# The lower half of each expert's first product with the rows stationary, split in two parts, and turned by transposes

## The edit

For hidden columns 0 to 511 of an expert, the turned rows `x_hi`, `x_lo` are now stationary and the weights move: 12 float32r matmuls of 128x512 (`x_hi` with `w1_hi`, `x_hi` with the low part, `x_lo` with `w1_hi`) into the bank that later takes the second product. ScalarE copies that result to `h_rows`, and TensorE turns it by four transposes into the bank where the relu reads it. Columns 512 to 1023 are computed as before, and the transposes stand in the middle of them. ScalarE rounds the lower half of the next expert's `w1` into `w1_hi` in two pieces, and the rows into `x_hi`; VectorE subtracts both. The low part of the weights is written over the raw ones. `res` has two places in place of four, and the one-hot `chosen` and `ht_x` have other places. ScalarE's loop over experts is written out. New semaphores are left out below.

```diff
--- before.py
+++ after.py
@@ -221,19 +221,26 @@
         dm.close()
         features_memory.close()
 
+        with ExitStack() as low:
+            w1_low_more = sb("w1_low_more", [P, XB - 2, DT, F2], F32R, low)
         w1_more = sb("w1_more", [P, XB - 2, DT, F2])
         w2_hi, w2_lo = sb("w2_hi", [P, FT2, DM], F32R), sb("w2_lo", [P, FT2, DM], F32R)
         xst = sb("xst", [P, 2, DM])
         ht_hi, ht_lo = sb("ht_hi", [P, F2], F32R), sb("ht_lo", [P, F2], F32R)
-        ht_x = sb("ht_x", [P, F2])
-        sb("rest_of_dense_memory", [P, 2 * DT * N + (16 + TT) * CH - (2 * FT2 * DM + (XB - 2) * DT * F2 + 2 * DM + 3 * F2)])
-
+        w1_hi = sb("w1_hi", [P, DT, F2 // 2], F32R)
+        x_hi, x_lo = sb("x_hi", [P, DM], F32R), sb("x_lo", [P, DM], F32R)
+
+        with ExitStack() as low:
+            w1_low_raw = sb("w1_low_raw", [P, 2, DT, F2], F32R, low)
         w1_raw = sb("w1_raw", [P, 2, DT, F2])
         w2_raw = sb("w2_raw", [P, 2, FT2, DM])
         w1_of = [w1_raw[:, 0], w1_raw[:, 1]] + [w1_more[:, b] for b in range(XB - 2)]
+        w1_low = [w1_low_raw[:, 0], w1_low_raw[:, 1]] + [w1_low_more[:, b] for b in range(XB - 2)]
+        ht_x = w1_more[:, 0, 0, :]
         y = sb("y", [P, NT, ROW])
         xs = sb("xs", [P, XB, ROW])
-        res = raw_rows[:].rearrange("p a b d -> p (a b) d")
+        res = raw_rows[:, 0]
+        h_rows = raw_rows[:, 1, 0, :]
         r8 = lambda name, dt=F32: sb(name, [P, NT, E], dt)
         r1 = lambda name, dt=F32: sb(name, [P, NT], dt)
         logits = sb("logits", [P, NT, E + 1])
@@ -262,7 +269,7 @@
         last_turn_ps = (turn_ps, h_ps[0], h_ps[1], acc_ps[0])
         rank_ps = logit_ps[:, 64:64 + (NT + 1) * E].rearrange("p (t e) -> p t e", e=E)
         xst_ps, ht_ps, moe_ps = bank[0:2], [bank[2:4], bank[4:6]], bank[6:8]
-        chosen = ht_x[:, 0:TT * P].rearrange("p (t s) -> p t s", s=P)
+        chosen = h_rows.rearrange("p (t s) -> p t s", s=P)
         early_rows = xs[:, XB - 1, :]
 
         gate_all = w2_raw[:, 1].rearrange("p n d -> p (n d)")
@@ -905,17 +915,42 @@
                     if (f + 1) % (FT2 // PIECES) == 0:
                         last.then_inc(second_done, 1)
 
+            def first_rows_product(b, s):
+
+                k_ = 0
+                low = w1_low[b][:, :, 0:F2 // 2]
+                for x, w in ((x_hi, w1_hi), (x_hi, low), (x_lo, w1_hi)):
+                    for d in range(DT):
+                        last = pe.matmul(moe_ps[s][:], x[:, d * P:(d + 1) * P], w[:, d, :], start=(k_ == 0), stop=(k_ == 3 * DT - 1))
+                        k_ += 1
+                last.then_inc(rows_done, 1)
+
+            def turn_hidden(n, s):
+
+                pe.wait_ge(h_rows_ready, n + 1)
+                for j in range(FT2 // 2):
+                    last = pe.transpose(ht_ps[s][0][:, j * P:(j + 1) * P], h_rows[:, j * P:(j + 1) * P], ident)
+                last.then_inc(first_done, 1)
+
             def expert(n, it, b):
                 s = b % 2
                 pe.wait_ge(xst_ready, n + 3)
                 pe.wait_ge(w1_in[b], 16 * it + 16)
-                for last in first_product(b, xst[:, s, :], ht_ps[s]):
-                    last.then_inc(first_done, 1)
+                pe.wait_ge(x_lo_ready, n + 1)
+                pe.wait_ge(w1_lo_ready, 2 * n + 2)
+                pe.wait_ge(moe_free, n + 1)
+                first_rows_product(b, s)
+                for f in range(FT2 // 2, FT2):
+                    if f == 3 * FT2 // 4:
+                        turn_hidden(n, s)
+                    for d in range(DT):
+                        last = pe.matmul(ht_ps[s][1][:, f % 4 * P:(f % 4 + 1) * P], w1_of[b][:, d, f * P:(f + 1) * P],
+                                         xst[:, s, d * P:(d + 1) * P], start=(d == 0), stop=(d == DT - 1))
+                last.then_inc(first_done, 1)
 
                 turn_rows(n + 1, it + (b + 1) // XB, (b + 1) % XB)
                 pe.wait_ge(low_dve, LOW_DVE * n + LOW_DVE)
                 pe.wait_ge(low_pool, n + 1)
-                pe.wait_ge(moe_free, n + 1)
                 second_product(n, s)
 
             def first_rows():
@@ -1129,6 +1164,19 @@
             def turned_rows(n, s):
                 act.wait_ge(xst_full, n + 1)
                 act.copy(xst[:, s, :], xst_ps[s][:]).then_inc(xst_ready, 1)
+                act.copy(x_hi[:], xst_ps[s][:]).then_inc(x_hi_ready, 1)
+
+            def high_first(n):
+                act.wait_ge(w1_in[n % XB], 16 * (n // XB) + 16)
+                if n:
+                    act.wait_ge(rows_done, n)
+                for k in (0, 1):
+                    dims = slice(k * DT // 2, (k + 1) * DT // 2)
+                    act.copy(w1_hi[:, dims, :], w1_of[n % XB][:, dims, 0:F2 // 2]).then_inc(w1_hi_ready, 1)
+
+            def hidden_rows(n, s):
+                act.wait_ge(rows_done, n + 1)
+                act.copy(h_rows, moe_ps[s][:]).then_inc(h_rows_ready, 1)
 
             def high_hidden(n, s, h):
                 act.wait_ge(first_done, 2 * n + h + 1)
@@ -1136,6 +1184,9 @@
 
             def expert(n, turn, s, more=True):
 
+                hidden_rows(n, s)
+                if more:
+                    high_first(n + 1)
                 for h in (0, 1):
                     high_hidden(n, s, h)
                 if more:
@@ -1146,12 +1197,10 @@
             act.wait_ge(early_in, 16 * FT)
             for k in range(PIECES):
                 high_second(0, 0, 0, k)
+            high_first(0)
             turned_rows(0, 0)
-            with act.Fori(0, E // 2 - 1) as i:
-                for s in (0, 1):
-                    expert(2 * i + s, i, s)
-            expert(E - 2, E // 2 - 1, 0)
-            expert(E - 1, E // 2 - 1, 1, more=False)
+            for n in range(E):
+                expert(n, n // 2, n % 2, more=n + 1 < E)
 
             act.wait_ge(plan_ready, 1)
             count = act.value_load(n_extra[0:1, 0:1], min_val=0, max_val=XTRA)
@@ -1454,8 +1503,21 @@
             dve.tensor_copy(n_extra[:], xend[:, E - 1:E]).then_inc(plan_ready, 1)
 
 
+            def low_first(n):
+
+                for k in (0, 1):
+                    dims = slice(k * DT // 2, (k + 1) * DT // 2)
+                    dve.wait_ge(w1_hi_ready, 2 * n + k + 1)
+                    dve.tensor_tensor(w1_low[n % XB][:, dims, 0:F2 // 2], w1_of[n % XB][:, dims, 0:F2 // 2],
+                                      w1_hi[:, dims, :].bitcast(F32), ALU.subtract).then_inc(w1_lo_ready, 1)
+
+            def low_rows_of(n):
+                dve.wait_ge(xst_ready, n + 3)
+                dve.wait_ge(x_hi_ready, n + 1)
+                dve.tensor_tensor(x_lo[:], xst[:, n % 2, :], x_hi[:].bitcast(F32), ALU.subtract).then_inc(x_lo_ready, 1)
+
             def finish(b):
-                return dve.scalar_tensor_tensor(res[:, b, :], moe_ps[b % 2][:], xs[:, b, DM:DM + 1], xs[:, b, 0:DM],
+                return dve.scalar_tensor_tensor(res[:, b % 2, :], moe_ps[b % 2][:], xs[:, b, DM:DM + 1], xs[:, b, 0:DM],
                                                 ALU.mult, ALU.add)
 
             def low_hidden(n, s, h):
@@ -1464,20 +1526,25 @@
                 dve.scalar_tensor_tensor(ht_lo[:, half], ht_ps[s][h][:], 0.0, ht_hi[:, half].bitcast(F32),
                                          ALU.max, ALU.subtract).then_inc(relu_ready, 1)
 
+            low_first(0)
+            low_rows_of(0)
             dve.wait_ge(rows_out, 16 * NT)
             for k in range(1, PIECES):
                 low_second(0, 0, k)
             for n in range(E):
 
                 s, b = n % 2, n % XB
+                if n + 1 < E:
+                    low_first(n + 1)
                 for h in (0, 1):
                     low_hidden(n, s, h)
                 if n + 1 < E:
+                    low_rows_of(n + 1)
                     for k in range(1, PIECES - 1):
                         low_second(n + 1, 1 - s, k)
                 dve.wait_ge(second_done, PIECES * n + PIECES)
-                if n >= XB:
-                    dve.wait_ge(res_out[b], 16 * (n // XB))
+                if n >= 2:
+                    dve.wait_ge(res_out[(n - 2) % XB], 16 * ((n - 2) // XB + 1))
                 if n == 0:
                     dve.wait_ge(xs_in[0], 16)
                 finish(b).then_inc(moe_free, 1)
```

More of the change, by code:

```diff
@@ L315, in build @@
         xst_full, xst_ready, first_done = sem("xst_full"), sem("xst_ready"), sem("first_done")
+        w1_hi_ready, w1_lo_ready, x_hi_ready, x_lo_ready = (
+            sem("w1_hi_ready"), sem("w1_lo_ready"), sem("x_hi_ready"), sem("x_lo_ready"))
+        rows_done, h_rows_ready = sem("rows_done"), sem("h_rows_ready")
         w2_hi_ready, low_dve, low_pool = sem("w2_hi_ready"), sem("low_dve"), sem("low_pool")
@@ L1611, in scatter @@
                 return pool.indirect_dma_start(
-                    out, bass.IndirectOffsetOnAxis(xs[:, b, DM + 1:DM + 2].bitcast(U32), 0), res[:, b, :], None,
+                    out, bass.IndirectOffsetOnAxis(xs[:, b, DM + 1:DM + 2].bitcast(U32), 0), res[:, b % 2, :], None,
```

## The program it belongs to

```python
def _moe2_ref(x, w_skip, w_gate, w1, w2):       # x (1536, 512), w1 (8, 512, 1024), w2 (8, 1024, 512)
    do_compute = x @ w_skip > 0
    out = x.copy()
    xc = x[do_compute]
    logits = xc @ w_gate
    e_idx = np.argmax(logits, axis=1)
    # gate_w: the softmax of the logits at e_idx
    for e in range(8):
        mask = e_idx == e
        h = np.maximum(xc[mask] @ w1[e], 0.0)            # the first product
        y[mask] = gate_w[mask, None] * (h @ w2[e])       # the second product
    out[do_compute] = xc + y
    return out
```

## Baseline

| | us |
|---|---|
| median of three runs | 659.47 |
| lowest and highest | 658.98, 659.99 |
| the profiled execution's own time | 659.28 |
| its span in the profile | 657.4 |
| TensorE busy (matmul) | 634.5 (97%) |
| VectorE busy | 388.8 (59%) |
| ScalarE busy | 370.8 (56%) |
| GpSimd busy | 369.7 (56%) |

### One profiled run, no edit

How to read it: one execution, slowest core, us unless ns; L and a number is a source line. 1 busy time by engine, 2 the same in 40 slices (tenths; PEclk the granted TensorE clock), 3 DMA queues, 4 the chain that set the end, 5 groups by cost and what they waited for, 6 DMA issues and landing times.

```text
span 657.4 us, 11196 instructions
## 1 busy us (share of the span) xinstructions
PE 634.5 (97%) x3479; PEld 563.8 (86%) x3479; DVE 388.8 (59%) x729; ACT 370.8 (56%) x573; POOL 369.7 (56%) x259
## 2 busy tenths in 40 slices
PE   7799999999999999989999999999999989999996
PEld 6688999999999989878888888888888879999995
DVE  6577777686868677443334777336777354554452
ACT  3366777777777789444445665446656352434440
POOL 2456888898989883365555444554445644322321
PEclk9799999999999999999999999999999989999999
DMA  7757787886959653243445444464435575999710
GB/s 168 146 107 163 162 198 162 174 178 151 220 128 234 128 159 90 74 126 119 120 129 159 151 137 156 141 212 132 158 125 165 170 246 201 403 400 369 244 34 24
DMA packets 97980, 111.16 MB, mean 169 GB/s; under 512 B 36867, under 2 KB 63715, under 8 KB 97952
## 3 DMA queue, kind: packets, MB, share of 16 engines
q1 hardware_dynamic: 95390, 105.94, 57.5%
q10 hardware_dynamic: 962, 1.78, 1.3%
q0 software_dynamic: 1600, 3.10, 1.2%
HBM read 76.57 MB, written 13.45 MB: 137 GB/s over the span
## 4 chain that ended last, share of the span: by engine, by line
PE 55%; issue 21%; POOL 13%; DMA 5%; DVE 4%; ACT 2%; POOLq 1%; SPq 0%; ACTq 0%; DVEq 0%
PE value_ps L693 12%; PE bank L891 9%; POOL wo_lo L1565 7%; PE bank L903 7%; POOL wi_lo L1561 5%; PE work_ps L654 5%; PE score_ps L672 5%; PE score_ps L675 4%; PE bank L763 3%; DMA q_lm<-shift_rows 3%; PE work_ps L639 2%; DVE half_max L1215 1%; PE bank L773 1%; PE bank L774 1%; PE bank L772 1%
## 5 line engine op out<-in xcount | busy, mean ns | idle before, releaser
L1532 POOL TENSOR_TENSOR probs_lo<-probs,probs_hi 128x772 fp32r<-128x772 f32 x84 | 159.5, 1902 | 41.4 <-ACT probs L989 41.3
L1565 POOL TENSOR_TENSOR wo_lo<-raw_rows,wo_hi 128x512 fp32r<-128x512 f32 x48 | 63.3, 1319 | 91.5 <-ACT wo_hi L1057 90.7
L1215 DVE TENSOR_REDUCE half_max<-work_ps 128x1 f32<-128x384 f32 x184 | 98.6, 554 | 25.1 <-PE work_ps L654 18.9
L987 ACT ACTIVATE probs_hi<-score_ps 128x768 fp32r<-128x768 f32 x96 | 78.4, 817 | 55.6 <-PE score_ps L675 54.9
L1561 POOL TENSOR_TENSOR wi_lo<-raw_rows,wi_hi 128x512 fp32r<-128x512 f32 x48 | 71.0, 1479 | 38.1 <-ACT wi_hi L1010 35.8
L1312 DVE TENSOR_TENSOR gf<-bank,sig 128x512 f32<-128x512 f32 x48 | 33.2, 691 | 97.5 <-ACT sig L1069 97.4
L1069 ACT ACTIVATE sig<-bank 128x512 f32<-128x512 f32 x48 | 28.7, 598 | 105.3 <-PE bank L763 105.3
L989 ACT ACTIVATE probs<-score_ps 128x768 f32<-128x768 f32 x96 | 77.9, 811 | 0.0
L772 PE MATMUL bank<-wo_hi,g_hi 128*128 128x512 f32 x188 | 73.2, 390 | 2.1 <-DVE g_lo L1318 2.1
L774 PE MATMUL bank<-wo_hi,g_lo 128*128 128x512 f32 x188 | 73.1, 389 | 0.0
L773 PE MATMUL bank<-wo_lo,g_hi 128*128 128x512 f32 x188 | 73.1, 389 | 0.0
(11 more groups left out here) (178 smaller groups left out, 1287.0 us busy)
## 6 DMA issues: line engine op xcount, KB each, us to landing
w_raw<-in_moe_w SPq DMA_DIRECT2D x8, 2048.0 KB, 11.3
raw_rows<-in_moe_w_in SPq DMA_DIRECT2D x48, 256.0 KB, 2.8
raw_rows<-in_moe_w_out SPq DMA_DIRECT2D x48, 256.0 KB, 2.6
w_raw<-in_moe_w SPq DMA_DIRECT2D x16, 512.0 KB, 3.9
w_more<-in_moe_w SPq DMA_DIRECT2D x4, 2048.0 KB, 10.5
q_hh<-hi_rows SPq DMA_DIRECT2D x30, 192.0 KB, 3.5
expert_rows<-pad_rows SPq DMA_DIRECT2D x19, 257.0 KB, 4.4
raw_q<-in_q SPq DMA_DIRECT2D x16, 192.0 KB, 4.1
```

The lines of the kernel that those rows point to most:

```text
L1215: dve.tensor_reduce(half_max[a][:, x, h:h + 1], ps, AX.X, ALU.max).then_inc(work_free, 1)
L1532: pool.tensor_tensor(probs_lo[s % RING][:], probs[s % 2][:], probs_hi[s % RING][:].bitcast(F32), ALU.subtract).then_inc(probs_ready, 1)
L1565: pool.tensor_tensor(wo_lo[:, s, :], raw_out[:, s, :], wo_hi[:, s, :].bitcast(F32), ALU.subtract).then_inc(wo_ready, 1)
```

## Timing with the edit

New time over old: 1.0068, so slower.

The kernel with the change took 663.25 us (median of 6 runs, 662.96 to 666.48) against 659.73 us before (6 runs, 656.92 to 660.67): ratio 1.0068 with a 95% interval of 1.0044 to 1.0091. It is slower, and the time lies above the forecast range of 658.1 to 661.6 us.

What follows compares the result with a forecast made beforehand. TensorE was taken to set the time where the change acts. First expert +1.0 us, experts 1 to 6 -0.8 us together, last expert -0.4 us: sum -0.2 us, predicted 659.4 us, between 658.1 and 661.6 us.

Steps and rivals of the forecast that it cites:

- The first expert's price: Start of the first expert: product about 1.4 us later, less its own 0.4 us, so about +1.0 us.
- a second copy: First expert, between the copy of the turned rows and its product: one more copy, 0.6 us.
- a subtraction: First expert, behind the second copy and ahead of the product: a subtraction of 0.6 to 0.8 us.
- set GpSimd aside: VectorE's weight subtractions: disturbance held unlikely, as GpSimd's subtraction falls in the second product, the new ones in the first.
- The steady gain of experts 1 to 6: TensorE saves 0.38 us per expert, waits about 0.25 us: 0.13 us gain each, 0.8 us together.
- The chain: Experts 1 to 6: ScalarE's roundings, VectorE's subtractions, low hidden part until 7.45 us; TensorE would want it at 7.2.
- The last expert's own 0.4 us: Last expert: it has no next weights to prepare, so it gains the whole 0.4 us.
- The strongest way to slower: VectorE's weight subtractions at 1.53 us, not 1.21: 0.64 us for seven experts, 4.5 us, time 663.8 us; thought unlikely.

Runs made afterwards that it cites:

- second profile: The change run again, unaltered, on the chip where the kernel before took 658.90 us: 663.40 us, ratio 1.0065.

## Looking back

### Why the prediction was wrong

The change made the kernel slower by 0.68% (663.25 us against 659.73), and the cause is the start of the first expert. There the work that the change puts between the turned rows and the product has nothing to hide behind, and it took 4.4 us: from the copy of the turned rows to the first second product 8.56 us before and 12.93 us after. With the first expert's product left as it was, the seven others as in the change, that stretch was 8.77 us and the kernel took 659.18 us, level with before.

**The first expert's price was put at +1.0 us; it was +4.4 (4.0 in a second profile).** This is the step that failed. The price was made up of a second copy (0.6 us) and a subtraction (0.6 to 0.8) ahead of work of TensorE that is 0.4 us shorter. One of its terms was far too small, and one was left out.

First, VectorE's subtraction for the low part of the rows was put at 0.6 to 0.8 us. The one of the first expert took 2.32 us, the others 0.69. The timeline of the kernel with the change (start us, duration us, engine; L1517 is this subtraction, L1686 GpSimd's for the weights `w2` of the first expert, L924 the new rows product) and the durations of L1517 (ns, min/median/max):

```profile
549.95 2.46 POOL L1686 TENSOR_TENSOR w_lo<-w_raw,w_hi 128x1024 fp32r<-128x1024 f32 x1
550.63 2.32 DVE L1517 TENSOR_TENSOR x_lo<-xst,x_hi 128x512 fp32r<-128x512 f32 x1 [0.42 <-ACT x_hi L1167]
...
553.20 1.58 PE L924 MATMUL bank<-w_hi,x_hi 128*128 128x512 f32 x4 [3.78 <-DVE x_lo L1517]
```

```profile
L1517 DVE TENSOR_TENSOR x_lo<-xst,x_hi x8: 691/691/2321, 550.6 to 642.0; 128x512 fp32r<-128x512 f32 x8
```

GpSimd subtracts the first weights from 549.95 to 552.41, and VectorE's instruction, issued at 550.63, ends 0.54 us after it. The trace of the kernel before already showed that GpSimd instruction right there, beside the copy of the rows that began at 546.59:

```profile
546.52 2.36 POOL L1619 TENSOR_TENSOR w_lo<-w_raw,w_hi 128x1024 fp32r<-128x1024 f32 x1
```

The prediction set GpSimd aside because its subtraction falls in the second product, which holds for the other seven experts only; and the spread of VectorE's weight subtractions before the change, 1.21 to 2.20 us, had warned of such a disturbance. The cause was shown from both sides. With GpSimd held back until the rows were split, the subtraction took 0.69 us. With GpSimd untouched and the same subtraction reading one operand from PSUM in place of SBUF, it ran inside GpSimd's instruction in 0.69 us, and the kernel took 661.11 us against 663.40 on the same chip. The Trainium skill, "GPSIMD Engine Reference", section "Key points", says that GpSimd shares its SBUF interfaces with VectorE and they contend where a VectorE instruction has two SBUF inputs. The traces agree: 2.32 us with two inputs in SBUF, 0.69 us with one in PSUM.

Second, nothing was put down for TensorE's clock. TensorE stood idle for 3.8 us, and the rows product behind it took 4.59 us in place of the 2.73 of later experts, 1.9 us more. The windows of the kernel with the change (us, busy us of PE, PEld, DVE, ACT, POOL, then the granted clock, DMA share, GB/s):

```profile
549.50:553.20 3.70, 0.00 (x0) 0.03 (x1) 3.28 (x3) 1.03 (x2) 2.89 (x2) 1.00 0.27 57
553.20:557.80 4.60, 4.60 (x14) 3.66 (x15) 3.16 (x3) 0.00 (x0) 0.00 (x0) 0.63 0.60 221
...
562.40:568.10 5.70, 5.70 (x25) 4.73 (x26) 2.94 (x3) 4.15 (x6) 2.41 (x1) 1.00 1.04 409
```

The mean granted clock was 0.63 in the 4.6 us of that product, so TensorE ran part of them at 1.2 GHz, and 1.00 (2.4 GHz) after them. In a second profile 3.5 us of idle time were followed by 0.63 again; there the first four matmuls still took 1.17 us, as at full speed, and the next two groups of four 1.80 and 1.91. Where the wait was 2.2 us (GpSimd held back, or the rows from PSUM), the clock was 1.00 and the 12 matmuls took 3.0 us; so they did where 60 filling matmuls took the place of the wait. So about 1.6 of the 1.9 us are the lower clock, and 0.3 are the first matmul behind a wait. Before the change TensorE was idle for only 0.8 us there. With the filling alone the kernel took 662.93 us against 663.40, no clear difference, so the price of the clock is shown by the profiles and not by the medians. The Trainium skill, "TensorE: Matmul & The Clock Gate", section "What's actually happening", says that the chip sets the gate by how busy TensorE has been lately, with half and full rate as the two levels; the traces agree, 0.63 after 3.8 us of idle time and 1.00 after 2.2.

Without the first of the two errors the forecast of this stretch holds, and the second goes with it: with the rows from PSUM it was 9.72 us, 1.2 us more than before, where 1.0 had been forecast. These 1.2 us, the 1.6 of the halted subtraction (2.32 - 0.69) and the 1.6 of the clock make up the 4.4. At a price of 1.0 us the time would have stayed inside the range of 658.1 to 661.6 us even without the gains that follow (an estimate: 659.7 + 1.0).

**The steady gain of experts 1 to 6 was put at 0.13 us each (0.38 us less work for TensorE, less a wait of 0.25); it was none.** The chain was the forecast one: ScalarE's two roundings, VectorE's two subtractions of 1.2 us, then the low hidden part, which ended at 7.3 us after the expert's start where 7.45 was forecast. But the wait costs more than its length. TensorE would have been ready at 7.17 us and began at 7.33, and the first matmul behind a wait then shows its whole length, which the second product's 5.75 us tell (5.46 without a wait). The wait (0.16) and this (0.29) are together 0.45 us and take all of the gain: the period is 13.08 to 13.12 us against 13.07. With the low hidden part taken between the two weight pieces the wait was gone and the period was 12.62 us. The gain of the new product on TensorE is therefore 0.45 us for each expert, slightly more than the 0.38 forecast; only VectorE's order kept it back.

**The last expert's own 0.4 us** were there in part: no weight subtractions stand in front of its second product, but the second product before it still carries the extra 0.3 us, so it came 0.15 us earlier (12.92 us behind that one's start, 13.07 before the change).

**The strongest way to slower** named about the measured time, 663.8 us, by another mechanism: weight subtractions disturbed in seven experts at 1.53 us each. They were not (1.22 us, all sixteen of `w1`). That the measured time came near was luck. Contention did come, but on the one subtraction that TensorE waited for with nothing else to do.

So the loss of 3.5 us by the medians (4.5 in a second comparison) is the start's 4.4 us (4.0); the eight second products after it begin within 91.5 us, before as after. With both faults taken away (first expert as before, low hidden part earlier) the kernel took 655.67 us, ratio 0.9949 to before.

### What to carry to other kernels

A pipelined change has a first round in which its preparation hides behind nothing: price that round by its own timeline, with every engine's instruction at that very place, and not by the steady state. Where TensorE waits on one short VectorE instruction, look for a GpSimd instruction beside it and give the VectorE one an operand in PSUM if it can have it, or change who goes first; and count a long wait twice, since the work behind it may run at the lower clock. When the gain for each round (0.45 us here) is no larger than a short wait and its overhead (0.16 and 0.29 us), the order of the small instructions on the helping engines decides whether there is a gain at all.

### What the runs showed of the hardware that had not been expected

- A VectorE subtraction with both operands in SBUF, begun inside GpSimd's subtraction, did nearly all of its work behind that one's end (2.32 us in place of 0.69), and one with an operand in PSUM did not notice it (0.69 us). Three weight subtractions that began 1.92 and 0.92 us before GpSimd's ended took 5.28 and 4.28 us in place of 3.48.
- The first matmul behind a short wait made the group longer by about 0.3 us beside the wait itself (24 matmuls in 5.75 us in place of 5.46).
- TensorE's clock stayed at full speed behind 2.2 us of idle time and had a mean of 0.63 in the 4.6 us behind 3.5 and 3.8 us.
- Two profiles of the same kernel differed by 2.8 us in stages that the change does not touch (549.46 against 546.68 at the same instruction), and a first reading could have charged them to the change.
